# An order change on VectorE: both halves of one subtraction placed together behind another, and a weight split moved to the front of the step

### What is the reference?

```python
for t in range(S):                                   # attention, S = 768, D = 64
    state = gamma * state + einsum('bhd,bhe->bhde', k[:, :, t], v[:, :, t])
    y[:, :, t] = scale * einsum('bhd,bhde->bhe', q[:, :, t], state)
x = y.transpose(0, 2, 1, 3).reshape(B * S, H * D)    # 3072 x 512
h = x @ w_in                                         # 3072 x 1024
e = exp(h - max(h)); sm = e / (sum(e) + 1e-9)
solu = h * sm
ln = (solu - mean(solu)) / sqrt(var(solu) + 1e-6) * g_ln
z = ln @ w_out                                       # 3072 x 512
h2 = z @ moe2_w_in                                   # 3072 x 2048
out = (h2 * cos(h2)) @ moe2_w_out                    # 3072 x 512
```

### What was edited?

`PL0` and `PL1` become one stage `PL` that does both halves one after the other. In a step it stands behind `T0`, where `PL0` stood ahead of it. `WE` moves from behind `U` to right behind `SC`. No instruction is added or removed. In the list of the second step (`n == 1`) the merged stage has the same place as the two had.

```diff
-STEP = [("PK", 0), ("PV", 0), ("L1a", 2), ("SC", 1), ("PL0", 1), ("T0", 3), ("PL1", 1),
-        ("L1b", 2), ("DL", 1), ("T1", 3), ("EX", 2), ("ST", 1), ("WS", 0),
-        ("O0", 1), ("SH", 1), ("U", 2), ("WE", 1), ("PQ", 0),
-        ("PN", 0), ("L2a", 3), ("O1", 1), ("YT", 4), ("SL", 1), ("SQ", 2), ("L2b", 3), ("CEN", 2), ("VAR", 2), ("WH", 0),
+STEP = [("PK", 0), ("PV", 0), ("L1a", 2), ("SC", 1), ("WE", 1), ("T0", 3), ("PL", 1), ("L1b", 2),
+        ("DL", 1), ("T1", 3), ("EX", 2), ("ST", 1), ("WS", 0),
+        ("O0", 1), ("SH", 1), ("U", 2), ("PQ", 0), ("PN", 0),
+        ("L2a", 3), ("O1", 1), ("YT", 4), ("SL", 1), ("SQ", 2), ("L2b", 3), ("CEN", 2), ("VAR", 2), ("WH", 0),
         ("WD", 0)]
...
-        early = {(1, "PL1"): (0,), (1, "PQ"): (1,), (1, "O1"): (2, 3),
+        early = {(1, "PL"): (0,), (1, "PQ"): (1,), (1, "O1"): (2, 3),
...
-        late = {"PL1": [("TA", 0)],
+        late = {"PL": [("TA", 0)],
...
-                first = [("SC", 1), ("PK", 0), ("PL0", 1), ("PL1", 1), ("DL", 1), ("ST", 1), ("O0", 1), ("PV", 0),
+                first = [("SC", 1), ("PK", 0), ("PL", 1), ("DL", 1), ("ST", 1), ("O0", 1), ("PV", 0),
...
-                elif name in ("PL0", "PL1"):
-                    g = int(name == "PL1")
-                    wait(dve, ph_done, b, t, 2, g)
-                    dve.tensor_tensor(p_l[:, g, :], p_m[:, g, :], p_h[:, g, :].bitcast(F32),
-                                      ALU.subtract).then_inc(pl_done, 1)
+                elif name == "PL":
+                    for g in range(2):
+                        wait(dve, ph_done, b, t, 2, g)
+                        dve.tensor_tensor(p_l[:, g, :], p_m[:, g, :], p_h[:, g, :].bitcast(F32),
+                                          ALU.subtract).then_inc(pl_done, 1)
```

### What does the profiler show before the change?

One profiled execution on the slowest core, in us unless ns is written; L12 is line 12 of the kernel. 1 busy time (PEld: TensorE's weight loads), 2 busy tenths in 40 slices (PEclk: granted clock), 3 DMA queues, 4 the chain that ended last, 5 costly groups with the idle time before them and its releaser, 6 DMA issues.

```text
span 942.5 us, 14589 instructions
## 1 busy us (share of the span) xinstructions
PE 917.3 (97%) x4912; PEld 820.2 (87%) x4912; DVE 694.9 (74%) x1052; ACT 562.9 (60%) x923; POOL 291.9 (31%) x282
## 2 busy tenths in 40 slices
PE   3799999999999999999999999999999999999998
PEld 3588888888888888888999999999999999999997
DVE  7988798888988898867666686566765566756564
ACT  5656666666666676646554566454756465645453
POOL 2376777767876877641000000000000000000000
PEclk8799999999999999999999999999999999999999
DMA  7422454634635456247895445634447443454301
GB/s 281 152 72 96 146 202 163 220 126 144 240 139 181 153 172 222 107 145 258 297 306 168 115 125 162 211 113 122 115 120 244 123 122 111 123 178 125 111 10 67
DMA packets 106520, 148.18 MB, mean 157 GB/s; under 512 B 7408, under 2 KB 77040, under 8 KB 106480
## 3 DMA queue, kind: packets, MB, share of 16 engines
q1 hardware_dynamic: 106480, 147.69, 48.1%
HBM read 112.01 MB, written 35.65 MB: 157 GB/s over the span
## 4 chain that ended last, share of the span: by engine, by line
PE 95%; DVE 3%; ACT 1%; DMA 1%; issue 0%; POOL 0%; SPq 0%; DVEq 0%; POOLq 0%
PE bank L324 30%; PE bank L321 30%; PE bank L323 30%; PE bank L627 2%; PE bank L574 1%; PE bank L662 1%; DVE w1i_l L1158 1%; PE bank L576 0%; DMA raw<-qT 0%; DVE w1o_l L1163 0%; DVE q_l L1107 0%; ACT q_h L777 0%; DVE x_l L1149 0%; DVE p_l L1123 0%; DMA out<-o_a 0%
## 5 line engine op out<-in xcount | busy, mean ns | idle before, releaser
L321 PE MATMUL bank<-yc_h,ring 128*128 128x384 f32 x448 | 151.5, 338 | 0.0
L323 PE MATMUL bank<-yc_l,ring 128*128 128x384 f32 x448 | 151.4, 338 | 0.0
L324 PE MATMUL bank<-yc_h,ring 128*128 128x384 f32 x448 | 151.0, 337 | 0.0
L1049 POOL TENSOR_TENSOR y_raw<-y_raw,t 128x768 f32<-128x768 f32 x4 | 7.4, 1852 | 361.3 <-DVE yc_l L1234 361.3
L1252 DVE SCALAR_TENSOR_TENSOR gg<-turns,c 128x768 f32<-128x768 int32 x64 | 61.0, 953 | 63.7 <-ACT turns L866 63.7
L872 ACT ACTIVATE gg<-gg 128x768 f32<-128x768 f32 x64 | 54.2, 846 | 80.2 <-DVE gg L1259 80.1
L866 ACT ACTIVATE turns<-c 128x768 int32<-128x768 f32 x64 | 54.2, 847 | 79.2 <-DVE c L1322 76.7
L321 PEld LDWEIGHTS bank<-yc_h,ring 128*128 128x128 f32 x448 | 84.1, 188 | 7.9 <-issue 0.5
L323 PEld LDWEIGHTS bank<-yc_l,ring 128*128 128x128 f32 x448 | 84.2, 188 | 7.2
L321 PE MATMUL bank<-w1i_h,x_h 128*128 128x512 f32 x192 | 78.6, 410 | 6.5 <-DVE work L1175 3.7
L324 PEld LDWEIGHTS bank<-yc_h,ring 128*128 128x128 f32 x448 | 84.1, 188 | 0.0
(11 more groups left out here) (129 smaller groups left out, 2444.0 us busy)
## 6 DMA issues: line engine op xcount, KB each, us to landing
ring<-w_split SPq DMA_DIRECT2D x224, 256.0 KB, 2.8
w_split<-w_out SPq DMA_DIRECT2D x16, 896.0 KB, 6.2
w2o_split<-wo_out SPq DMA_DIRECT2D x16, 512.0 KB, 2.9
w2o<-w2o_split SPq DMA_DIRECT2D x8, 1024.0 KB, 7.7
raw<-kT SPq DMA_DIRECT2D x24, 256.0 KB, 2.7
raw<-qT SPq DMA_DIRECT2D x24, 256.0 KB, 2.9
raw<-kn SPq DMA_DIRECT2D x24, 256.0 KB, 3.8
raw<-vn SPq DMA_DIRECT2D x24, 256.0 KB, 4.8
```

Source lines behind the costliest of these rows:

```text
L321: eng.matmul(dst, ah, bh, start=first and i == 0, stop=False, skip_group_check=read_between)
L323: eng.matmul(dst, ah, bl, start=False, stop=False, skip_group_check=read_between)
L324: m = eng.matmul(dst, al, bh, start=False, stop=last_one and i == n - 1, skip_group_check=read_between)
L1049: return pool.tensor_tensor(dst, a, b, op)
```

### How long did it take before?

| what | value |
|---|---|
| median of 3 runs | 944.48 us |
| profiled execution, its own time | 944.27 us |
| its span in the trace | 942.5 us |
| PE (TensorE) busy | 917.3 us, 97% |
| DVE (VectorE) busy | 694.9 us, 74% |
| ACT (ScalarE) busy | 562.9 us, 60% |
| POOL (GpSimd) busy | 291.9 us, 31% |
| chain that ended last | PE 95%, DVE 3%, ACT 1%, DMA 1% |

### Faster or slower?

The edit cost 0.78% of the run time.

The changed kernel takes 952.06 us (median of 4 runs, 951.91 to 952.61) against 944.8 us for the kernel before on the same chip (4 runs): 7.3 us longer, ratio 1.0078 with a 95% interval of 1.006 to 1.0095. The profiled execution took 953.58 us, with a span of 951.8 us. That is 9.3 us more than in the profile before; 1.7 us of it have already arisen when the fourth step's O0 starts (54.68 us where it was 53.02), and from 40 to 60 us the granted clock was 0.74 here and 0.83 there.

What follows compares the result with a forecast made beforehand. TensorE, always busy where the change acts, was taken to bound the kernel, so the change could only make it wait. 944.48 plus about 0.3 us for the fourth step gave 944.8 us; range 943.8 to 946.8 us.

Steps and rivals of the forecast that it cites:

- That TensorE sets the time: From 240 to 340 us TensorE is busy for 100.00 of 100.00 us, VectorE for 86.42; almost nothing to gain.
- the end of p_l's first half: Before O0: p_l ends at about 257.5 us, 0.3 us to spare, if the weight split takes 1.51 us.
- the one about what comes behind: Behind p_l: row maximum about 1.1 us later, flowing into exponent and product; VectorE regains 1.51 us well before the next step.
- The strongest way to the other side: At O0: split and p_l both take 1.5 us, O0 waits 0.15 us or more in 20 steps; about 948 us, 15%.
- The forecast of no change: Whole kernel: 944.8 us, no change by 0.2%, with 80% for that.
- The fourth step: At its O0: p_l ends at 53.1 to 53.35, TensorE wants it at 53.05; costs 0.1 to 0.3 us, once or twice.

### Why was the prediction wrong?

The main cause. TensorE, whose matmuls ran back to back from 60 to 440 us, now waits in 15 steps for p_l, the low part of the first half of the scores, which its stage O0 reads. Its weight loads wait 6.8 us for p_l and for z_l (the low part of what the transposes made), where they waited 0.6, and the kernel is 7.3 us slower (952.06 against 944.8). Two things do it together. The new order puts the weight split and z_l between the scores and p_l. And the row maximum, which the merged pair pushes back, delays ScalarE and then GpSimd, whose subtraction n_l now starts 0.06 us ahead of VectorE's s_l in place of 1.10; s_l takes 1.72 us on average in place of 0.88, so that the next step's scores are masked 0.97 us later against TensorE's work (3.98 us ahead of the place of O0 in place of 4.95). Taking either away takes most of the cost away: with n_l cut to an eighth of its width the changed kernel took 945.69 us, and with the split cut to an eighth 946.12 us. That VectorE is late is not enough by itself: with a delayed n_l on the old order, which makes it nearly as late as in the changed kernel, the kernel took 944.38 us, no more than before.

Point by point:

- The forecast was 944.8 us, no change. That TensorE sets the time, and that the change can only make it wait, was right.
- The forecast had the end of p_l's first half 0.3 us ahead of O0 if the split took 1.51 us. For scores masked on time this holds, and there was even more to spare: with n_l cut short they were masked 4.95 us ahead of O0 again, and p_l's first half ended 0.70 us ahead of it. In the changed kernel the scores are masked 0.97 us later and p_l's first half takes 1.17 us in place of 1.06, so it ends at 263.89 where TensorE wanted it at 263.61, 0.28 us too late. With the split cut to an eighth GpSimd's k_l took 1.29 us in place of 1.74, p_l's first half 0.74 us in place of 1.17, and O0 in such a step did not wait, though the scores were masked as late.
- The step that failed is the one about what comes behind. The forecast saw the row maximum start 1.1 us later and held that this flows into exponent and product, and that VectorE gets the time back well ahead of the next step. Against O0's place the maximum starts 2.6 us later (1.66 us behind it in place of 0.91 ahead). VectorE does get its own time back: its copy ahead of s_l starts 8.47 us ahead of O0's place in place of 8.54. GpSimd doesn't: ScalarE's exponent, s_h and q_h follow the maximum, GpSimd's q_l and n_l follow those, and n_l, now 1.1 us later, falls on s_l, which takes 1.79 us in this step in place of 0.74. A transfer of delay from VectorE through ScalarE to GpSimd and back into VectorE wasn't followed.
- The strongest way to the other side was named as both operations taking 1.5 us under GpSimd's traffic, 0.15 us or a little more in each of 20 steps, 948 us at 15%. That O0 would wait for p_l was right. The lengths were not the reason (1.36 and 1.17 us in the step shown), and the size was too small: about 0.3 us in ordinary steps and 0.7 in the second split step of a batch, over 16 pieces and not 20. The forecast of no change had 80%, too much for a margin of 0.3 us.
- The fourth step was to cost 0.1 to 0.3 us for p_l at O0. In the changed kernel's profile it cost nothing, but TensorE's granted clock from 40 to 60 us was 0.74 there (0.83 before). With the merge alone, at 0.93, O0 waited 0.21 us for p_l in that step, as forecast, and with the split cut to an eighth, at 0.94, 0.20 us. The transposes ahead of it waited 0.7 us for z_l in both, but so they did in the old order with a delayed n_l, at 0.92, so that wait is not shown to come from the change.
- The parts can't be added. The split alone at the front cost 10.8 us and the merge alone 5.2 us, both together 7.3. With p_l's first half ahead of z_l, the front split delays z_l and the second transposes wait 10.3 us. With the merge alone, the split behind U comes late, so does the load of the next weight piece, and ScalarE waits 19.3 us for it in place of 4.3; in the changed kernel that wait is gone. How much of the merge's 5.2 us is due to it was not isolated.

What stays open: why the merge alone is slower with the short n_l (952.45 us) than with the whole one (949.66 us). ScalarE waits for the late load in both (18.9 and 19.3 us), and p_l, at 1442 ns on average against 1176, wasn't taken apart.

### What carries over to other kernels?

When work is moved on an engine that is not the bottleneck, the margin at the bottleneck has to be computed with the operations at their new places in time: list which ones of the other engines will now run beside them, and follow the delay around the loop (here row maximum, exponent, q_h, n_l, s_l, next p_m) before calling it absorbed. A margin of 0.3 us, or even of 0.7, is no margin where one operation ahead of it can stretch from 0.7 to 1.8 us. Ask the weight loads as well as the matmuls for waits, for a TensorE at 97% busy was losing 0.3 us in a step of 17.8.

### What did the runs show of the hardware?

- A float32 subtraction of VectorE with both inputs in SBUF, 128x512, takes 0.69 us when it starts first and 1.79 us when a GpSimd subtraction has started just ahead of it (n_l at 255.80 for 1.30 us, s_l at 255.86 for 1.79). A float32 operation of one SBUF tensor, 128x1024, was stretched in the same way, from 0.75 to 1.79 us, when n_l was delayed onto it. The row maximum and the copy, which read PSUM, kept 1.21 and 0.69 us beside GpSimd's work (the maximum at 256.90 in the kernel before, with an operation of GpSimd from 256.39 to 257.88; the copy at 249.27, with n_l from 248.89 to 250.18). The Trainium skill, page "SBUF — State Buffer", section "SBUF: two separate sides", says that of a GpSimd operation and a VectorE operation with two SBUF inputs (or in one of its two-port modes) whichever starts first gets the shared port pair for its whole instruction while the other blocks. The traces agree: s_l ended 0.55 us behind n_l's end, and with the delayed n_l, where s_l started first, it took 0.69 us and n_l 1.80 in place of 1.30.
- So the width of an operation says little about its length here: the split of 64 columns still took 0.89 us, and 512 columns 1.36, at the same place. Which of n_l and s_l started first, by less than 0.1 us, decided whether s_l or the operation behind it lost a microsecond.
